# Layer 1 of a two-layer kernel: the last 64 input columns laid as two token halves on the partitions

## The chip, the core and the metric

The kernel runs on one core of one Trainium2 chip, with its engines TensorE (PE, and its weight loads PEld), VectorE (DVE), ScalarE (ACT), GpSimd (POOL) and SyncE (SP, which only issues DMAs here). The metric is the device time of one execution in microseconds (us).

## The reference

The input `x` has 4 sequences of 4096 tokens with 192 columns. A causal convolution with 7 taps comes first (softmax over the taps, one set of taps for each of 8 groups of 24 columns), then two feed-forward layers of width 2048 over all 16384 tokens:

```python
# _attn_ref: w = softmax(weight) over the 7 taps, x padded with 6 zero tokens in front
out = np.einsum('hk,bskhg->bshg', w, x_unf)
# _moe_ref
h = x @ w_in
g = h * np.cos(h)
return (g @ w_out).astype(np.float32)
# _moe2_ref
h = x @ w_in
g = np.where(h > 0.0, h, alpha * (np.exp(np.minimum(h, 0.0)) - 1.0))
return (g @ w_out).astype(np.float32)
```

## The kernel before

Tokens lie on the free axis, in tiles of 512 (`TOK`). Layer 1 runs over 32 tiles, each of 8 *pairs* of 128-wide chunks of the hidden width, layer 2 does the same over 32 tiles; between them the activations go through a tensor in HBM. Every factor is split into a high and a low part, so that a product of float32 precision is made of several matmuls of 128x512. The 192 columns are two parts: *part 0* has columns 0 to 127, on 128 partitions. *Part 1* has the last 64 columns, which lie **twice**, on partitions 0 to 63 and again on 64 to 127; in `xb` the upper copy then becomes the low part of the lower one, so that one matmul takes both.

In one tile, pair r (0 to 7) goes through: `first_product` on PE (10 matmuls into one of three PSUM slots), a range reduction in turns and ACT's absolute value and sine (L501 round on ACT, L608 on DVE, L510 and L518 on ACT), `g` on DVE (L619), `g_hi` on DVE (L360; for r6 and r7 on ACT, L367), `g_lo` on POOL (L372), and `second_product` on PE (10 matmuls, L269 and L275, into `acc_a` and `acc_b`).

The order is written by hand, in steps of one pair on each engine. Step k (1 to 8) of a tile holds the `second_product` of pair k (pair 0 of the next tile for k = 8), the `first_product` three pairs ahead (`LEAD`), and DVE's `g` and `g_hi` two pairs ahead. In steps 2 and 3 (`is_late`) the second product stands before the first one. The input of later tiles is prepared between these:

- SP loads `x` (`load_raw`, L698 and L699, two DMAs), part 1 twice over.
- PE turns it in step 1 (`turn_input`, L430, 8 transposes of 128x128 into the PSUM slot "turn"). That slot's next user is the first product of pair 7.
- ACT copies it to `x_t` in step 2 (`take_input`, L473, L474, L476; `past` keeps the last 6 tokens as the halo of the sequence's next tile).
- DVE makes the convolution, 14 instructions over 512 columns (`mix`, L559 and L562; m counts them, part m % 2, tap m // 2), spread over steps 3 to 8 by `mix_steps = {3: 3, 4: 3, 5: 2, 6: 2, 7: 2, 8: 2}`. In steps 6, 7 and 8 one of the two is of part 0 and one of part 1.
- ACT writes `xa_hi` and `xb` in step 1 of the next tile (`hi_parts`, L298 and L299), POOL `xa_lo` (L304), and DVE the low half of `xb` in step 2 (`lo_part_b`, L310).

A tile's output leaves `acc_b` in step 8 on ACT and step 7 of DVE: ACT copies `y_b_lo` and `y_a` (L317, L318), and DVE adds `y_b` (L338), which waits for `y_b_lo`, between L608 and the `g` of pair 1. `first_product` waits for the `g` of the pair that had its slot before: pair 1's for that of pair 6.

Of the kernel before, what the change touches and what calls it, by code (L numbers as in the profile page):

```python
# [22 lines left out]
F32 = mybir.dt.float32  # L23
# [5 lines left out]
P = 128  # L29
# [49 lines left out]
def mixed_ffn_kernel(nc: bass.Bass, x, weight, w_in1, w_out1, w_in2, w_out2, out):  # L79
# [19 lines left out]
    with ExitStack() as ctx:  # L99
# [193 lines left out]
        def hi_parts(act, s, src_a, src_b, i, t):  # L295
# [122 lines left out]
        def turn_input(pe, i, t):  # L418

            b = t % 2  # L420
            pe.wait_ge(s1.x_loaded[b], i * (BATCH // 2 * 32) + 32 * (t // 2 + 1))
            if not (isinstance(i, int) and i * BATCH + t < 2):
                pe.wait_ge(s1.g_ready, pairs(i, PAIRS * (t - 2) + before1["turn"] + 1))
            elif t == 1:
                pe.wait_ge(x_taken, 3)
            dst = slots[slot1["turn"]]
            for part in range(2):
                for q in range(BLOCKS):
                    src = x_raw[:, b, q * 256 + part * P:q * 256 + (part + 1) * P]
                    mm = pe.transpose(dst[:, part * TOK + q * P:part * TOK + (q + 1) * P], src, ident[:])  # L430
            mm.then_inc(x_turned, 1)

        def pe_layer1(pe):
            pe.wait_ge(ident_ready, 1)
            turn_input(pe, 0, 0)
            turn_input(pe, 0, 1)
            pe.wait_ge(w_lo, FIRST_PIECES)
            pe.sem_inc(s1.g_free, G_BUFS)

            def step(i, c):  # L440
                if c == 2 - LEAD:
                    pe.wait_ge(x_taken, 6)
                if c == 0:
                    pe.wait_ge(w_lo, EARLY_PIECES)
                if is_late(c):
                    second_product(pe, s1, layers[0], i, c)
                if pair_exists(i, c + LEAD):
                    t = (c + LEAD) // PAIRS
                    first_product(pe, s1, layers[0], slot1, before1, i, c + LEAD, x_taken,
                                  tiles(i, t + 3, 3) if tile_exists(i, t + 2) else None)  # L450
                if c >= 0 and pair_exists(i, c) and not is_late(c):
                    second_product(pe, s1, layers[0], i, c)
                t, k = body(c)
                if c >= 1 and k == 1 and tile_exists(i, t + 2):
                    turn_input(pe, i, t + 2)
                if c == 0:
                    pe.wait_ge(w_lo, PIECES)

            return step
# [6 lines left out]

        def take_input(act, i, t):

            turned = slots[slot1["turn"]][:].rearrange("p (a n) -> p a n", a=2)
            act.wait_ge(x_turned, tiles(i, t + 1))  # L470
            if not (isinstance(i, int) and i * BATCH + t == 0):
                act.wait_ge(mix_step, tiles(i, t, MIX))
            act.activation(x_t[:, :, 0:HALO], past[:, t % BATCH], ACT.Copy).then_inc(x_taken, 1)  # L473
            act.activation(x_t[:, :, HALO:], turned, ACT.Copy).then_inc(x_taken, 1)  # L474
            act.wait_ge(x_taken, i * (3 * BATCH) + 3 * t + 1)
            act.activation(past[:, t % BATCH], turned[:, :, TOK - HALO:], ACT.Copy).then_inc(x_taken, 1)  # L476

        def act_layer1(act):
            act.wait_ge(past_zero, 1)
            take_input(act, 0, 0)  # L480

            def hi_of_weights(m):
                wait_stage(act, m)
                act.activation(pieces[m][2], stage_view(m), ACT.Copy, scale=pieces[m][4]).then_inc(w_hi, 1)


            act.wait_ge(taps_step, 3)
            act.activation(taps[:], taps[:], ACT.Exp).then_inc(taps_exp, 1)
            for m in range(EARLY_PIECES):
                hi_of_weights(m)  # L490
            act.wait_ge(mix_step, MIX)
            hi_parts(act, s1, mixed[:, 0, :], mixed[:, 1, :], 0, 0)
            take_input(act, 0, 1)

            def round_turns(i, c):

                if not pair_exists(i, c):
                    return
                n = slot1[c % PAIRS]
                act.wait_ge(s1.h_ready, pairs(i, c + 1))  # L500
                act.activation(phase[:, n, :], slots[n][:],  # L501
                               ACT.Identity, bias=ROUND).then_inc(s1.inner, 1)

            def fold(i, c):

                if not pair_exists(i, c):
                    return
                n = slot1[c % PAIRS]
                act.wait_ge(s1.reduced, pairs(i, c + 1))
                act.activation(phase[:, n, :], phase[:, n, :], ACT.Abs).then_inc(s1.folded, 1)  # L510

            def cosine(i, c):

                if not pair_exists(i, c):
                    return
                n = slot1[c % PAIRS]
                act.wait_ge(s1.folded, pairs(i, c + 1))
                act.activation(phase[:, n, :], phase[:, n, :], ACT.Sin,  # L518
                               bias=math.pi / 2, scale=-TWO_PI).then_inc(s1.func, 1)

            def step(i, c):
                t, k = body(c)
                if c == 2 - LEAD:
                    act.wait_ge(w_lo, EARLY_PIECES)
                if c >= 1 and k == PAIRS:
                    take_output(act, s1, i, t)
                if not is_late(c):
                    round_turns(i, c + LEAD)
                fold(i, c + 2)
                g_hi_on_act(act, s1, i, c + 1)  # L530
                cosine(i, c + 2)
                if is_late(c):
                    round_turns(i, c + LEAD)
                if c < 0:
                    hi_of_weights(EARLY_PIECES + c + LEAD)
                if c >= 1 and k == 1 and tile_exists(i, t + 1):
                    act.wait_ge(mix_step, tiles(i, t + 2, MIX))
                    act.wait_ge(s1.h_ready, pairs(i, PAIRS * t + LEAD))
                    hi_parts(act, s1, mixed[:, 0, :], mixed[:, 1, :], i, t + 1)
                if c >= 1 and k == 2 and tile_exists(i, t + 2):  # L540
                    take_input(act, i, t + 2)
                if isinstance(i, int) and c == SPLIT_STEP:
                    act.wait_ge(s1.h_ready, pairs(i, IT_PAIRS - PAIRS))
                    split_mid(act, 0, 0)

            return step

        def mix(dve, i, t, m):

            part, k = m % 2, m // 2  # L550
            src = x_t[:, part, k:k + TOK]
            w = taps[:, part, k:k + 1]
            if m == 0:
                dve.wait_ge(x_taken, tiles(i, t + 1, 3))
                if not (isinstance(i, int) and i * BATCH + t == 0):
                    dve.wait_ge(s1.x_lo, tiles(i, t))
                    dve.wait_ge(s1.xb_lo, tiles(i, t))
            if k == 0:
                dve.tensor_scalar(mixed[:, part, :], src, w, None, ALU.mult).then_inc(mix_step, 1)  # L559
            else:  # L560
                dve.wait_ge(mix_step, i * (BATCH * MIX) + MIX * t + m - 1)
                dve.scalar_tensor_tensor(mixed[:, part, :], src, w, mixed[:, part, :],  # L562
                                         ALU.mult, ALU.add).then_inc(mix_step, 1)

        def dve_layer1(dve):
            dve.memset(past[:], 0.0).then_inc(past_zero, 1)
# [28 lines left out]

            for m in range(FIRST_PIECES):
                lo_of_weights(m)
            lo_part_b(dve, s1, mixed[:, 1, :], 0, 0)
            for m in range(FIRST_PIECES, EARLY_PIECES):
                lo_of_weights(m)  # L600

# [19 lines left out]
            def step(i, c):  # L621
# [16 lines left out]
                if is_late(c):  # L638
                    reduce_turns(i, c + LEAD)
                if c >= 1 and k == 2 and tile_exists(i, t + 1):  # L640
                    lo_part_b(dve, s1, mixed[:, 1, :], i, t + 1)
                if c < 0:
                    lo_of_weights(EARLY_PIECES + c + LEAD)
                if c < 1:
# [45 lines left out]
        def load_raw(sp, i, t):  # L690
# [2 lines left out]
            step, batch = i + t // BATCH, t % BATCH  # L693
            if not (isinstance(i, int) and i * BATCH + t < 2):
                sp.wait_ge(x_turned, tiles(i, t - 1))
            dst = x_raw[:, b, :].rearrange("p (q d) -> p q d", q=BLOCKS)
            src = x[batch, bass.ds(step * TOK, TOK), :].rearrange("(q p) d -> p q d", p=P)
            sp.dma_start(dst[:, :, 0:D], src).then_inc(s1.x_loaded[b], 16)  # L698
            sp.dma_start(dst[:, :, D:D + DB], src[:, :, P:D]).then_inc(s1.x_loaded[b], 16)  # L699

# [226 lines left out]
```

## Time and profile before

| | |
|---|---|
| median of 3 runs | 2475.25 us (2473.04 to 2479.17) |
| the profiled execution | 2476.28 us, span of its trace 2474.3 us |
| granted TensorE clock, mean over the span | 0.997 |
| busy share of the span | PE 97%, PEld 79%, DVE 68%, ACT 64%, POOL 55% |
| layer 1, 560 to 800 us | PE 235.20 of 240 us, DVE 216.62, ACT 183.18, POOL 132.42 |
| layer 2, 1600 to 1900 us | PE 300.00 of 300 us, DVE 136.63, ACT 161.79, POOL 171.24 |

Matmuls are pipelined and their ends are modelled, so a busy PE is not one at its peak. In layer 2 PE shows no gap; in layer 1 it shows some, and DVE is busy nine tenths of the time.

### The profile page before, as it was taken

Reading aid. Unit: us, or ns where it says so; the run is one execution under the profiler, and the core shown is the slowest. Engines: PE = TensorE matmul, PEld = TensorE weight load, DVE = VectorE, ACT = ScalarE, POOL = GpSimd, SP = SyncE. Lnnn points to the kernel's source line nnn. Section 1 sums busy time; section 2 is a strip of 40 time slices with the busy share of each in tenths; the row PEclk is TensorE's granted clock in tenths of the full one; section 3 lists DMA queues with packets and bytes.
Section 4 is the critical chain, followed back from the end, with each engine's and each line's share of the span. In section 5 each row is a group of like instructions: output and inputs, shape, how many; then the busy total and the mean of one; then the engine's idle time right before and its main releaser. Section 6 shows DMA issues by size and latency. Waiting matters only on the chain.

```text
span 2474.3 us, 31367 instructions
## 1 busy us (share of the span) xinstructions
PE 2403.8 (97%) x10688; PEld 1965.0 (79%) x10688; DVE 1688.4 (68%) x1840; ACT 1595.7 (64%) x1803; POOL 1372.0 (55%) x596
## 2 busy tenths in 40 slices
PE   4999999999999999999899999999999999999999
PEld 3878778787787877877688888888888888888887
DVE  7999898998999989999874444444444444444443
ACT  4777777777777777777675555555555555555554
POOL 2555555555555555555766555555555555555554
PEclk9999999999999999999999999999999999999999
DMA  3010010110101101011200000000000000000000
GB/s 94 16 31 23 22 30 15 30 30 15 30 15 30 30 15 30 15 30 47 57 21 26 30 19 26 30 21 23 30 21 23 30 21 23 30 21 23 30 13 13
DMA packets 77430, 66.56 MB, mean 27 GB/s; under 512 B 25169, under 2 KB 62033, under 8 KB 77393
## 3 DMA queue, kind: packets, MB, share of 16 engines
q1 hardware_dynamic: 77393, 66.09, 9.2%
q8 instruction: 21, 0.34, 0.1%
q14 instruction: 16, 0.13, 0.0%
HBM read 40.90 MB, written 25.17 MB: 27 GB/s over the span
## 4 chain that ended last, share of the span: by engine, by line
PE 72%; DVE 12%; issue 8%; ACT 4%; POOL 3%; DVEq 0%; DMA 0%; POOLq 0%; SPq 0%; ACTq 0%
PE acc_a L269 20%; PE acc_b L275 13%; PE slot L250 8%; PE slot L254 8%; PE slot L253 8%; PE slot L251 8%; PE slot L252 8%; DVE mixed L562 4%; DVE g L619 3%; POOL g_lo L372 3%; DVE g_hi L360 2%; DVE phase L608 2%; ACT phase L510 2%; ACT phase L518 1%; PE slot L799 1%
## 5 line engine op out<-in xcount | busy, mean ns | idle before, releaser
L372 POOL TENSOR_TENSOR g_lo<-g,g_hi 128x1024 fp32r<-128x1024 f32 x512 | 1251.4, 2444 | 1072.9 <-DVE g_hi L360 879.6
L864 DVE SCALAR_TENSOR_TENSOR g<-phase,slot 128x1024 f32<-128x1024 f32 x256 | 312.6, 1221 | 629.3 <-ACT phase L835 611.2
L833 ACT ACTIVATE phase<-slot 128x1024 f32<-128x1024 f32 x256 | 263.4, 1029 | 494.0 <-PE slot L254 494.0
L501 ACT ACTIVATE phase<-slot 128x1024 f32<-128x1024 f32 x256 | 263.4, 1029 | 252.4 <-PE slot L254 250.5
L250 PE MATMUL slot<-xa_hi,in_a_hi 128*128 128x512 f32 x1024 | 403.9, 394 | 12.7 <-DVE g L619 6.7
L253 PE MATMUL slot<-xb,in_b_hi 128*128 128x512 f32 x1024 | 400.0, 391 | 0.0
L251 PE MATMUL slot<-xa_lo,in_a_hi 128*128 128x512 f32 x1024 | 400.0, 391 | 0.0
L252 PE MATMUL slot<-xa_hi,in_a_lo 128*128 128x512 f32 x1024 | 399.8, 390 | 0.0
L254 PE MATMUL slot<-xb,in_b_lo 128*128 128x512 f32 x1024 | 399.5, 390 | 0.0
L619 DVE TENSOR_TENSOR g<-phase,slot 128x1024 f32<-128x1024 f32 x256 | 310.8, 1214 | 86.2 <-ACT phase L518 86.0
L360 DVE CAST g_hi<-g 128x1024 fp32r<-128x1024 f32 x448 | 346.2, 773 | 11.2
L269 PE MATMUL acc_a<-g_lo,out_a_hi 128*128 128x512 f32 x1024 | 321.3, 395 | 29.4 <-POOL g_lo L372 29.3
L608 DVE SCALAR_TENSOR_TENSOR phase<-phase,slot 128x1024 f32<-128x1024 f32 x256 | 307.5, 1211 | 35.7 <-ACT phase L501 35.5
L269 PE MATMUL acc_a<-g_hi,out_a_hi 128*128 128x512 f32 x1024 | 321.9, 395 | 3.2 <-DVE g_hi L360 3.2
L275 PE MATMUL acc_b<-g_lo,out_b 128*128 128x512 f32 x1024 | 316.8, 391 | 0.0
L269 PE MATMUL acc_a<-g_hi,out_a_lo 128*128 128x512 f32 x1024 | 316.0, 390 | 0.0
L275 PE MATMUL acc_b<-g_hi,out_b 128*128 128x512 f32 x1024 | 315.8, 390 | 0.0
L510 ACT ACTIVATE phase<-phase 128x1024 f32<-128x1024 f32 x256 | 269.5, 1053 | 48.7 <-DVE phase L608 48.6
L562 DVE SCALAR_TENSOR_TENSOR mixed<-x_t,taps,mixed 128x512 f32<-128x512 f32 x384 | 297.6, 816 | 0.0
L835 ACT ACTIVATE phase<-phase 128x1024 f32<-128x1024 f32 x256 | 271.5, 1061 | 8.1
L518 ACT ACTIVATE phase<-phase 128x1024 f32<-128x1024 f32 x256 | 271.0, 1058 | 6.1
L269 PEld LDWEIGHTS acc_a<-g_lo,out_a_hi 128*128 128x128 f32 x1024 | 186.1, 188 | 86.4 <-POOL g_lo L372 49.5
(77 smaller groups left out, 2462.5 us busy)
## 6 DMA issues: line engine op xcount, KB each, us to landing
x_raw<-in_x SPq DMA_DIRECT2D x32, 384.0 KB, 3.5
out<-out_t SPq DMA_DIRECT2D x32, 384.0 KB, 2.6
mid<-y_a SPq DMA_DIRECT2D x32, 256.0 KB, 2.0
x_raw<-mid SPq DMA_DIRECT2D x32, 256.0 KB, 2.8
x_raw<-mid SPq DMA_DIRECT2D x64, 128.0 KB, 2.9
x_raw<-in_x SPq DMA_DIRECT2D x32, 128.0 KB, 3.2
mid<-y_b SPq DMA_DIRECT2D x32, 128.0 KB, 2.3
stage<-in_moe_w_out SPq DMA_DIRECT2D x4, 512.0 KB, 4.2
```

The lines of the kernel that those rows point to most:

```text
L250: pe.matmul(dst, lhsT=layer.in_a_hi[:, f], rhs=xa_hi[:, b, :], start=True, stop=False)
L251: pe.matmul(dst, lhsT=layer.in_a_hi[:, f], rhs=xa_lo[:, b, :], start=False, stop=False)
L252: pe.matmul(dst, lhsT=layer.in_a_lo[:, f], rhs=xa_hi[:, b, :], start=False, stop=False)
L253: pe.matmul(dst, lhsT=layer.in_b_hi[:, f], rhs=xb[:, b, :], start=False, stop=False)
L254: mm = pe.matmul(dst, lhsT=layer.in_b_lo[:, f], rhs=xb[:, b, :], start=False, stop=True)
L269: mm = pe.matmul(acc_a[:], lhsT=weights[:, k, :], rhs=src[:, b, n], start=(first and k == 0), stop=(last and k == CHUNKS - 1))
L275: mm = pe.matmul(acc_b[:], lhsT=layer.out_b[:, k, :, :].rearrange("p a d -> p (a d)"), rhs=src[:, b, n], start=(first and k == 0), stop=(l ...
L360: dve.tensor_copy(g_hi[:, c % G_BUFS, :], g[:, c % 2, :]).then_inc(s.g_hi_dve, 1)
L372: pool.tensor_tensor(g_lo[:, c % G_BUFS, :], g[:, c % 2, :], g_hi[:, c % G_BUFS, :].bitcast(F32), ALU.subtract).then_inc(s.g_lo_ready, 1)
L562: dve.scalar_tensor_tensor(mixed[:, part, :], src, w, mixed[:, part, :], ALU.mult, ALU.add).then_inc(mix_step, 1)
L608: dve.scalar_tensor_tensor(phase[:, n, :], phase[:, n, :], ROUND, slots[n][:], ALU.subtract, ALU.subtract).then_inc(s1.reduced, 1)
L619: dve.tensor_tensor(g[:, c % 2, :], phase[:, n, :], slots[n][:], ALU.mult).then_inc(s1.g_ready, 1)
```

## The change

Part 1 of the convolution no longer stands twice on the partitions. Partitions 0 to 63 hold its first 256 tokens and partitions 64 to 127 the second 256, so each of its 7 convolution instructions is 256 columns wide (`WIDE`). For this, `load_raw` loads the 64 columns once, as two halves (three DMAs in place of two); `turn_input` has six transposes in place of eight; `take_input` has six ACT instructions in place of three (the second half's halo comes from the first half's last 6 tokens), and each counts `x_taken` once. `hi_parts1` writes `xb` in three pieces of 64x256 in place of one of 128x512, two of them moved to the other half of the partitions or of the columns, and `lo_part_b1` makes the low half in two pieces of 64x256 in place of one of 64x512. The layer's matmuls, layer 2 and the order of the steps stay.

```diff
+        WIDE = (TOK, TOK // 2)
+        TAKES = 6
...
+        def hi_parts1(act, i, t):
+
+            b, half = t % 2, TOK // 2
+            act.activation(xa_hi[:, b, :], mixed[:, 0, :], ACT.Copy).then_inc(s1.x_hi, 1)
+            act.activation(xb[0:DB, b, 0:half], mixed[0:DB, 1, 0:half], ACT.Copy)
+            act.activation(xb[DB:P, b, half:TOK], mixed[DB:P, 1, 0:half], ACT.Copy)
+            act.activation(xb[0:DB, b, half:TOK], mixed[DB:P, 1, 0:half], ACT.Copy).then_inc(s1.x_hi, 1)
+
+        def lo_part_b1(dve, i, t):
+
+            b, half = t % 2, TOK // 2
+            dve.wait_ge(s1.x_hi, tiles(i, t + 1, 2))
+            dve.tensor_tensor(xb[DB:P, b, 0:half], mixed[0:DB, 1, 0:half], xb[0:DB, b, 0:half].bitcast(F32),
+                              ALU.subtract)
+            dve.tensor_tensor(xb[DB:P, b, half:TOK], mixed[DB:P, 1, 0:half], xb[DB:P, b, half:TOK].bitcast(F32),
+                              ALU.subtract).then_inc(s1.xb_lo, 1)
...
             dst = slots[slot1["turn"]]
-            for part in range(2):
-                for q in range(BLOCKS):
-                    src = x_raw[:, b, q * 256 + part * P:q * 256 + (part + 1) * P]
-                    mm = pe.transpose(dst[:, part * TOK + q * P:part * TOK + (q + 1) * P], src, ident[:])
+            for q in range(BLOCKS + BLOCKS // 2):
+                n = slice(q * P, (q + 1) * P)
+                mm = pe.transpose(dst[:, n], x_raw[:, b, n], ident[:])
             mm.then_inc(x_turned, 1)
...
             act.activation(x_t[:, :, 0:HALO], past[:, t % BATCH], ACT.Copy).then_inc(x_taken, 1)
-            act.activation(x_t[:, :, HALO:], turned, ACT.Copy).then_inc(x_taken, 1)
-            act.wait_ge(x_taken, i * (3 * BATCH) + 3 * t + 1)
-            act.activation(past[:, t % BATCH], turned[:, :, TOK - HALO:], ACT.Copy).then_inc(x_taken, 1)
+            act.activation(x_t[:, 0, HALO:], turned[:, 0:TOK], ACT.Copy).then_inc(x_taken, 1)
+            act.activation(x_t[:, 1, HALO:HALO + half], turned[:, TOK:TOK + half], ACT.Copy).then_inc(x_taken, 1)
+            act.wait_ge(x_taken, i * (TAKES * BATCH) + TAKES * t + 1)
+            act.activation(x_t[DB:P, 1, 0:HALO], turned[0:DB, TOK + half - HALO:TOK + half],
+                           ACT.Copy).then_inc(x_taken, 1)
+            act.activation(past[:, t % BATCH, 0], turned[:, TOK - HALO:TOK], ACT.Copy).then_inc(x_taken, 1)
+            act.activation(past[0:DB, t % BATCH, 1], turned[DB:P, TOK + half - HALO:TOK + half],
+                           ACT.Copy).then_inc(x_taken, 1)
...
             part, k = m % 2, m // 2
-            src = x_t[:, part, k:k + TOK]
+            n = WIDE[part]
+            src = x_t[:, part, k:k + n]
+            dst = mixed[:, part, 0:n]
...
-                dve.scalar_tensor_tensor(mixed[:, part, :], src, w, mixed[:, part, :],
-                                         ALU.mult, ALU.add).then_inc(mix_step, 1)
+                dve.scalar_tensor_tensor(dst, src, w, dst, ALU.mult, ALU.add).then_inc(mix_step, 1)
...
-            dst = x_raw[:, b, :].rearrange("p (q d) -> p q d", q=BLOCKS)
+            dst_a = x_raw[:, b, 0:TOK].rearrange("p (q d) -> p q d", q=BLOCKS)
+            dst_b = x_raw[:, b, TOK:TOK + TOK // 2].rearrange("p (j h d) -> p h j d", j=2, h=2)
             src = x[batch, bass.ds(step * TOK, TOK), :].rearrange("(q p) d -> p q d", p=P)
-            sp.dma_start(dst[:, :, 0:D], src).then_inc(s1.x_loaded[b], 16)
-            sp.dma_start(dst[:, :, D:D + DB], src[:, :, P:D]).then_inc(s1.x_loaded[b], 16)
+            sp.dma_start(dst_a, src[:, :, 0:P]).then_inc(s1.x_loaded[b], 16)
+            for h in range(2):
+                sp.dma_start(dst_b[:, h], src[:, 2 * h:2 * h + 2, P:D]).then_inc(s1.x_loaded[b], 16)
```

On ACT the instructions of steps 1 and 2 of a tile stood like this before: the two of `hi_parts`, the absolute value and sine of pair 4, the round of pair 5, the three of `take_input`, and the absolute value of pair 5.

```order
L298 ACTIVATE xa_hi<-mixed 128x512
L299 ACTIVATE xb<-mixed 128x512
L510 ACTIVATE phase<-phase 128x1024
L518 ACTIVATE phase<-phase 128x1024
L500 REGISTER_ALU
L501 ACTIVATE phase<-slot 128x1024
L470 ISA
L473 ACTIVATE x_t<-past 128x2x6
L474 ACTIVATE x_t<-slot 128x2x512
L475 ISA
L476 ACTIVATE past<-slot 128x12
L510 ACTIVATE phase<-phase 128x1024
```

They now stand like this (from the last two of the three pieces of `xb` on, with new line numbers: L534 and L542 are the absolute value and the sine, L525 the round). Nothing has changed places; the pieces of `hi_parts1` stand ahead of pair 4's absolute value, those of `take_input` ahead of pair 5's.

```order
L308 ACTIVATE xb<-mixed 64x256
L309 ACTIVATE xb<-mixed 64x256
L534 ACTIVATE phase<-phase 128x1024
L542 ACTIVATE phase<-phase 128x1024
L524 REGISTER_ALU
L525 ACTIVATE phase<-slot 128x1024
L488 ISA
L492 ACTIVATE x_t<-past 128x2x6
L493 ACTIVATE x_t<-slot 128x512
L494 ACTIVATE x_t<-slot 128x256
L495 ISA
L496 ACTIVATE x_t<-slot 64x6
```

On DVE, steps 6 and 7 of a tile stood like this before, from the first of step 6's two `mix` instructions to the `g` of pair 1 and the first `mix` of step 7.

```order
L562 SCALAR_TENSOR_TENSOR mixed<-x_t,taps,mixed 128x512
L561 REGISTER_ALU
L562 SCALAR_TENSOR_TENSOR mixed<-x_t,taps,mixed 128x512
L360 CAST g_hi<-g 128x1024
L606 REGISTER_ALU
L608 SCALAR_TENSOR_TENSOR phase<-phase,slot 128x1024
L337 REGISTER_ALU
L338 TENSOR_TENSOR y_b<-acc_b,y_b_lo 64x512
L619 TENSOR_TENSOR g<-phase,slot 128x1024
L561 REGISTER_ALU
L562 SCALAR_TENSOR_TENSOR mixed<-x_t,taps,mixed 128x512
```

Now the second `mix` of each step is 256 wide, and all else is in its old place.

```order
L588 SCALAR_TENSOR_TENSOR mixed<-x_t,taps,mixed 128x512
L587 REGISTER_ALU
L588 SCALAR_TENSOR_TENSOR mixed<-x_t,taps,mixed 128x256
L379 CAST g_hi<-g 128x1024
L631 REGISTER_ALU
L633 SCALAR_TENSOR_TENSOR phase<-phase,slot 128x1024
L356 REGISTER_ALU
L357 TENSOR_TENSOR y_b<-acc_b,y_b_lo 64x512
L644 TENSOR_TENSOR g<-phase,slot 128x1024
L587 REGISTER_ALU
L588 SCALAR_TENSOR_TENSOR mixed<-x_t,taps,mixed 128x512
```

## Rows read from the trace of the kernel before

**Rows 1.** Page, part 4: shares of the chain that ended last, by engine.

```profile
...
PE 72%; DVE 12%; issue 8%; ACT 4%; POOL 3%; DVEq 0%; DMA 0%; POOLq 0%; SPq 0%; ACTq 0%
...
```

**Rows 2.** Waits, 90 to 1140 us: who waited, total us, times, longest.

```profile
...
PE acc_a L269 <- POOL g_lo L372: 20.3, 28, 0.9
...
```

**Rows 3.** Chain that ended last, 560 to 720 us: start us, us, what.

```profile
...
618.03 0.24 PE slot L254
...
634.94 2.40 POOL g_lo L372
...
```

**Rows 4.** Timeline of PE, one tile: start us, us, what, [idle before <-releaser].

```profile
...
595.71 1.04 PE L430 MATMUL slot<-ident,x_raw 128*128 128x128 f32 x8
596.50 0.70 PE L269 MATMUL acc_a<-g_hi,out_a_hi 128*128 128x512 f32 x2
...
598.92 0.73 PE L269 MATMUL acc_a<-g_lo,out_a_hi 128*128 128x512 f32 x2 [0.78 <-POOL g_lo L372]
...
615.83 0.39 PE L250 MATMUL slot<-xa_hi,in_a_hi 128*128 128x512 f32 x1
...
```

**Rows 5.** Timeline of DVE, the same tile.

```profile
...
604.74 1.86 DVE L310 TENSOR_TENSOR xb<-mixed,xb 64x512 fp32r<-64x512 f32 x1
606.93 1.22 DVE L619 TENSOR_TENSOR g<-phase,slot 128x1024 f32<-128x1024 f32 x1 [0.33 <-ACT phase L518]
...
613.56 1.22 DVE L619 TENSOR_TENSOR g<-phase,slot 128x1024 f32<-128x1024 f32 x1 [1.09 <-ACT phase L518]
...
622.19 1.22 DVE L619 TENSOR_TENSOR g<-phase,slot 128x1024 f32<-128x1024 f32 x1 [0.60 <-ACT phase L518]
623.33 1.66 DVE L562 SCALAR_TENSOR_TENSOR mixed<-x_t,taps,mixed 128x512 f32<-128x512 f32 x2
...
626.65 0.67 DVE L338 TENSOR_TENSOR y_b<-acc_b,y_b_lo 64x512 f32<-64x512 f32 x1
627.25 1.20 DVE L619 TENSOR_TENSOR g<-phase,slot 128x1024 f32<-128x1024 f32 x1
...
631.44 1.21 DVE L619 TENSOR_TENSOR g<-phase,slot 128x1024 f32<-128x1024 f32 x1
...
```

**Rows 6.** Timeline of ACT, the same tile.

```profile
...
602.42 1.03 ACT L501 ACTIVATE phase<-slot 128x1024 f32<-128x1024 f32 x1 [2.64 <-PE slot L254]
...
604.74 1.06 ACT L510 ACTIVATE phase<-phase 128x1024 f32<-128x1024 f32 x1 [0.21 <-DVE phase L608]
...
625.96 0.60 ACT L317 ACTIVATE y_b_lo<-acc_b 64x512 f32<-64x512 f32 x1
...
629.44 1.06 ACT L518 ACTIVATE phase<-phase 128x1024 f32<-128x1024 f32 x1
...
```

**Rows 7.** Timeline of POOL, the same tile.

```profile
...
603.64 2.41 POOL L372 TENSOR_TENSOR g_lo<-g,g_hi 128x1024 fp32r<-128x1024 f32 x1
610.36 2.41 POOL L372 TENSOR_TENSOR g_lo<-g,g_hi 128x1024 fp32r<-128x1024 f32 x1 [4.31 <-DVE g_hi L360]
...
```

**Rows 8.** DVE by line and shape: count | busy us, mean ns | idle before.

```profile
...
L562 DVE SCALAR_TENSOR_TENSOR mixed<-x_t,taps,mixed 128x512 f32<-128x512 f32 x384 | 297.6, 816 | 0.0
...
L338 DVE TENSOR_TENSOR y_b<-acc_b,y_b_lo 64x512 f32<-64x512 f32 x32 | 21.6, 675 | 1.5 <-ACT y_b_lo L317 1.5
L332 DVE TENSOR_TENSOR y_b<-acc_b,y_b 64x256 f32<-64x256 f32 x32 | 13.7, 427 | 0.4
...
```

**Rows 9.** ACT by line and shape, same columns.

```profile
...
L474 ACT ACTIVATE x_t<-slot 128x1024 f32<-128x1024 f32 x32 | 32.7, 1021 | 0.0
...
L325 ACT ACTIVATE y_b<-acc_b 64x256 f32<-64x256 f32 x32 | 12.2, 383 | 13.7 <-PE acc_b L275 13.2
...
L473 ACT ACTIVATE x_t<-past 128x12 f32<-128x12 f32 x32 | 6.5, 203 | 1.1 <-PE slot L430 1.1
...
```

**Rows 10.** Timeline of DVE in the first tile.

```profile
...
87.46 0.68 DVE L338 TENSOR_TENSOR y_b<-acc_b,y_b_lo 64x512 f32<-64x512 f32 x1 [0.34 <-ACT y_b_lo L317]
...
```

**Rows 11.** Waits in the start-up, 0 to 80 us.

```profile
...
PE slot L250 <- DVE out_a_lo L593: 3.4, 1, 3.4
...
```

More of the change, by code:

```diff
@@ L420, in turn_input @@
             b = t % 2
-            pe.wait_ge(s1.x_loaded[b], i * (BATCH // 2 * 32) + 32 * (t // 2 + 1))
+            pe.wait_ge(s1.x_loaded[b], i * (BATCH // 2 * 48) + 48 * (t // 2 + 1))
             if not (isinstance(i, int) and i * BATCH + t < 2):
@@ L424, in turn_input @@
             elif t == 1:
-                pe.wait_ge(x_taken, 3)
+                pe.wait_ge(x_taken, TAKES)
             dst = slots[slot1["turn"]]
-            for part in range(2):
-                for q in range(BLOCKS):
-                    src = x_raw[:, b, q * 256 + part * P:q * 256 + (part + 1) * P]
-                    mm = pe.transpose(dst[:, part * TOK + q * P:part * TOK + (q + 1) * P], src, ident[:])
+            for q in range(BLOCKS + BLOCKS // 2):
+                n = slice(q * P, (q + 1) * P)
+                mm = pe.transpose(dst[:, n], x_raw[:, b, n], ident[:])
             mm.then_inc(x_turned, 1)
@@ L441, in step @@
                 if c == 2 - LEAD:
-                    pe.wait_ge(x_taken, 6)
+                    pe.wait_ge(x_taken, 2 * TAKES)
                 if c == 0:
@@ L449, in step @@
                     first_product(pe, s1, layers[0], slot1, before1, i, c + LEAD, x_taken,
-                                  tiles(i, t + 3, 3) if tile_exists(i, t + 2) else None)
+                                  tiles(i, t + 3, TAKES) if tile_exists(i, t + 2) else None)
                 if c >= 0 and pair_exists(i, c) and not is_late(c):
@@ L467, in take_input @@
         def take_input(act, i, t):
-            turned = slots[slot1["turn"]][:].rearrange("p (a n) -> p a n", a=2)
+            turned = slots[slot1["turn"]]
             act.wait_ge(x_turned, tiles(i, t + 1))
@@ L472, in take_input @@
                 act.wait_ge(mix_step, tiles(i, t, MIX))
+            half = TOK // 2
             act.activation(x_t[:, :, 0:HALO], past[:, t % BATCH], ACT.Copy).then_inc(x_taken, 1)
-            act.activation(x_t[:, :, HALO:], turned, ACT.Copy).then_inc(x_taken, 1)
-            act.wait_ge(x_taken, i * (3 * BATCH) + 3 * t + 1)
-            act.activation(past[:, t % BATCH], turned[:, :, TOK - HALO:], ACT.Copy).then_inc(x_taken, 1)
+            act.activation(x_t[:, 0, HALO:], turned[:, 0:TOK], ACT.Copy).then_inc(x_taken, 1)
[6 more added lines that the diff above has]
+                           ACT.Copy).then_inc(x_taken, 1)
         def act_layer1(act):
@@ L491, in act_layer1 @@
             act.wait_ge(mix_step, MIX)
-            hi_parts(act, s1, mixed[:, 0, :], mixed[:, 1, :], 0, 0)
+            hi_parts1(act, 0, 0)
             take_input(act, 0, 1)
@@ L538, in step @@
                     act.wait_ge(s1.h_ready, pairs(i, PAIRS * t + LEAD))
-                    hi_parts(act, s1, mixed[:, 0, :], mixed[:, 1, :], i, t + 1)
+                    hi_parts1(act, i, t + 1)
                 if c >= 1 and k == 2 and tile_exists(i, t + 2):
@@ L550, in mix @@
             part, k = m % 2, m // 2
-            src = x_t[:, part, k:k + TOK]
+            n = WIDE[part]
+            src = x_t[:, part, k:k + n]
+            dst = mixed[:, part, 0:n]
             w = taps[:, part, k:k + 1]
             if m == 0:
-                dve.wait_ge(x_taken, tiles(i, t + 1, 3))
+                dve.wait_ge(x_taken, tiles(i, t + 1, TAKES))
                 if not (isinstance(i, int) and i * BATCH + t == 0):
@@ L558, in mix @@
             if k == 0:
-                dve.tensor_scalar(mixed[:, part, :], src, w, None, ALU.mult).then_inc(mix_step, 1)
+                dve.tensor_scalar(dst, src, w, None, ALU.mult).then_inc(mix_step, 1)
             else:
                 dve.wait_ge(mix_step, i * (BATCH * MIX) + MIX * t + m - 1)
-                dve.scalar_tensor_tensor(mixed[:, part, :], src, w, mixed[:, part, :],
-                                         ALU.mult, ALU.add).then_inc(mix_step, 1)
+                dve.scalar_tensor_tensor(dst, src, w, dst, ALU.mult, ALU.add).then_inc(mix_step, 1)
         def dve_layer1(dve):
@@ L597, in dve_layer1 @@
                 lo_of_weights(m)
-            lo_part_b(dve, s1, mixed[:, 1, :], 0, 0)
+            lo_part_b1(dve, 0, 0)
             for m in range(FIRST_PIECES, EARLY_PIECES):
@@ L640, in step @@
                 if c >= 1 and k == 2 and tile_exists(i, t + 1):
-                    lo_part_b(dve, s1, mixed[:, 1, :], i, t + 1)
+                    lo_part_b1(dve, i, t + 1)
                 if c < 0:
```

## The prediction

> **What bounds the kernel now.** I first asked which layer has room. The table by stage says layer 1: there PE shows gaps and DVE is nearly always busy, while layer 2 has no gap and is not touched. The shares of the chain that ended last come next: after PE's 72% stands DVE with 12%, and DMA and SP's queue have 0% [rows 1]. Then I looked for the place where PE waits. Between 90 and 1140 us one wait recurs: PE waits 28 times, once in a tile, for POOL's `g_lo`, 20.3 us in all [rows 2]. In the timeline of one tile it stands right behind the transposes: PE turns the input at 595.71, goes on at 596.50 with pair 2's second product, and at 598.92 has stood idle for 0.78 us until pair 2's `g_lo` was there [rows 4]. This is step 2, where the second product stands ahead of the first one, so PE has nothing else to do.
>
> Why is that `g_lo` late? The chain, one tile later, says it: it goes from PE's first product of pair 1 at 618.03 to POOL's `g_lo` of pair 2 at 634.94 [rows 3], and DVE's timeline fills the stretch. DVE waits for ACT until 622.19 (the `g` of pair 0, 0.60 idle), and from there on works without a gap: two `mix` instructions at 623.33, `y_b` at 626.65, the `g` of pair 1 at 627.25, the `g` of pair 2 at 631.44 [rows 5]. So DVE starts this run when PE and ACT let it, and the run of steps 6, 7 and 8 is longer than PE's work beside it. Each of these three steps holds one `mix` of part 1. What the change is worth is what it takes from this run, up to the point where something else ends last.
>
> **The narrow mix instructions.** Seven of the fourteen go from 512 to 256 columns. The trace has no 256-wide one, but it has DVE's addition on 64 partitions at both widths: 0.675 us for 512 columns and 0.427 for 256 [rows 8]. 256 columns fewer thus save 0.25 us. From below, an instruction that is all fixed cost would save nothing; from above, one without any fixed cost would save half of the 0.816 that the mean `mix` takes [rows 8], 0.41. I take 0.25, since that pair of rows is the same engine at just these widths.
>
> Not all three savings pass on. In step 6 the `mix` ends 0.25 earlier, but the next instruction but two is `y_b`, and it needs ACT's `y_b_lo`, which ends at 625.96 + 0.60 = 626.56 [rows 6], only 0.09 before DVE begins `y_b`. In the first tile of the layer that wait is already there, 0.34 us [rows 10]. ACT's copy follows PE and ACT's own work and doesn't come earlier. So step 6 is worth 0.09. In step 7 the whole 0.25 counts, because the `g` of pair 2 at 631.44 needs ACT's sine, which ends at 629.44 + 1.06 = 630.50 [rows 6]: 0.94 of room, of which 0.34 is used. Step 8's 0.25 lies behind all waits. Sum: 0.09 + 0.25 + 0.25 = 0.59 us for each tile.
>
> **The two transposes.** Eight take 596.50 - 595.71 = 0.79 us [rows 4], so two are 0.20. They stand ahead of the wait: PE arrives 0.20 earlier and waits that much longer. As long as a wait is left, they are worth nothing. What is left: 0.78 - 0.59 + 0.20 = 0.39 us.
>
> **What ACT gets.** `hi_parts1` replaces one copy by three of 64x256. At 0.383 each [rows 9] they are at most 1.15 us of work, and next to them ACT sits idle for 2.64 us until PE has pair 5's first product [rows 6]. That cover is enough even if nothing were saved on the old copy. Pair 4's `g` comes later by up to that much, but its second product is not due before step 4. `take_input` moves 768 columns in place of 1024, so no more than the old 1.021, and has three small pieces in place of one, so two more of some 0.203 [rows 9]: +0.41 at most. Queued behind is pair 5's absolute value, which already waits 0.21 for DVE [rows 6]; 0.20 is left, and it delays pair 5's `g`, not the run that sets the end. I take both at nothing, and price their loss below.
>
> **The low half of `xb`.** Two instructions of 64x256 replace one of 64x512, which took 1.86 us at 604.74 [rows 5] while POOL was in a `g_lo` from 603.64 to 606.05 [rows 7]: most of it is a wait, and it ended 0.55 us after POOL did. The two halves, at 0.427 each, end 0.85 after it, 0.30 later. Behind it the `g` of pair 5 waits 0.33 for ACT anyway [rows 5]. Zero.
>
> **SP and DMA.** One more DMA a tile, fewer bytes. The loads are issued tiles ahead, and DMA and SP's queue have no share of the chain [rows 1]; zero.
>
> **The sum.** 30 tiles are mixed beside running pairs (tiles 2 to 31): 28 of them end in the waits of [rows 2], the last two in the last pass, where POOL also prepares layer 2's weights; I give them the same price, with nothing to 0.98 as bounds. 30 x 0.59 = 17.7. In the start-up the first two tiles are mixed; PE waits there 3.4 us for DVE at one place [rows 11], and six narrow `mix` instructions lie around it: 6 x 0.25 = 1.5 if all counts, 0 if weights are what DVE waits for. I take 1.0. 2476.28 - 18.7 = 2457.6 for the profiled execution, which ran 1.0 over the median: **2457 us**, 0.75% faster. Its own range: only the last `mix` counts, 30 x 0.25 = 7.5, to all three, 30 x 0.75 + 1.5 = 24, so 2451 to 2468.
>
> **Rivals.**
>
> *The wait vanishes.* If DVE's narrow instructions save more (0.41 each, and POOL's passes then block them less), the `g_lo` comes before PE needs it, and the transposes count too. That is 0.78 + 0.20 = 0.98 us a tile, 30 x 0.98 + 1.5 = 31: 2444 us. For it: the mean `mix` of 0.816 holds some waiting. Against it: `y_b` caps step 6. 13%.
>
> *Nothing is gained.* Another wait takes the place of the one removed: the tail is held by ACT (`y_b_lo`, then the sine of pair 2), or the narrow instruction costs nearly what the wide one did. Under 0.25 a tile: from 2468 to no change, or 2478 if the start-up loses 3 us. Against it: 0.94 us of room at the sine, and the 0.25 between the two widths. 14%.
>
> *Slower, by the port.* In step 2 the second half of `lo_part_b1` could lose to POOL and stand through a whole `g_lo` pass, 2.41 us [rows 7]. That delays the `g` of pair 5, then of pair 6, which now ends at 613.56 + 1.22 = 614.78, 1.05 before PE's first product of pair 1 at 615.83 needs it [rows 4, 5]. A delay of 2.41 would cost PE 1.36 a tile and give back 0.59: 28 x 0.77 = 22 us, 2497. It decides once the delay passes 1.05 + 0.59 = 1.64. Against it: behind that pass POOL has no work for 4.31 us [rows 7]. 9%. The Trainium skill (SBUF — State Buffer, "Who interferes with whom") has the rule for it: a VectorE instruction with two SBUF inputs and a GpSimd one that reads SBUF share a port pair, and whoever starts first keeps it for its whole instruction. This trace agrees: the 64x512 subtraction of 1.86 us ended 0.55 us after POOL's pass [rows 5, 7].
>
> **Chances.** The forecast has 64%. A measurement of this kernel can tell about 0.3%, 7.4 us, from no change. Faster: 64 + 13 = 77%; same 14%; slower 9%. The range takes in the likeliest case, the vanished wait and a little of "nothing": 2442 to 2471.
>
> **What would show it.** The 256-wide `mix` should be about 0.25 us shorter than the 512-wide one. `y_b` on DVE should wait for ACT's `y_b_lo` in nearly every tile, for some 0.1 to 0.2 us. PE's 28 waits for `g_lo` should fall from 20.3 us to about 11. There should be 192 transposes for 256, at no gain of their own. If PE waits at the first product of pair 1, or the run of DVE still ends as late as now, the prediction is wrong.

## The result, and the profile after

The changed kernel takes 2458.13 us (median of 4 runs, 2457.34 to 2459.83) against 2476.46 for the kernel before in the same session. The ratio is 0.9926, with a 95% interval of 0.9914 to 0.9938: 18 us faster, where 2457 us was forecast. Its profiled execution has a span of 2457.1 us (2474.3 before).

The chain of the changed kernel first, by engine and then in order of time; it answers to [rows 1] and [rows 3].

```profile
...
PE 80%; DVE 8%; issue 4%; POOL 3%; ACT 3%; DMA 0%; SPq 0%; DVEq 0%; POOLq 0%; ACTq 0%
...
```

```profile
...
587.21 2.41 POOL g_lo L391
...
613.59 1.03 ACT phase L525
...
616.68 0.61 ACT y_b_lo L336
...
617.92 1.20 DVE g L644
...
625.06 2.42 POOL g_lo L391
...
```

DVE's share has fallen from 12% to 8%. The chain still ends a tile in POOL's `g_lo` of pair 2, and from one `g_lo` (587.21) to the next (625.06) it is 37.85 us. It now leads over ACT's `y_b_lo` (L336) to the `g` of pair 1, as the forecast said of step 6.

The wait of [rows 2] in the changed kernel:

```profile
...
PE acc_a L271 <- POOL g_lo L391: 10.2, 28, 0.7
...
```

28 waits as before, 10.2 us in place of 20.3. In PE's timeline (compare [rows 4]) six transposes take 587.61 - 587.04 = 0.57 us, and the wait behind them is 0.42 in this tile:

```profile
...
587.04 0.82 PE L448 MATMUL slot<-ident,x_raw 128*128 128x128 f32 x6
587.61 0.71 PE L271 MATMUL acc_a<-g_hi,out_a_hi 128*128 128x512 f32 x2
...
589.67 0.73 PE L271 MATMUL acc_a<-g_lo,out_a_hi 128*128 128x512 f32 x2 [0.42 <-POOL g_lo L391]
...
```

DVE's timeline of the same tile, which answers to [rows 5]: the two halves of the low part of `xb`, then the run of steps 6 to 8.

```profile
...
595.70 1.69 DVE L315 TENSOR_TENSOR xb<-mixed,xb 64x256 fp32r<-64x256 f32 x1
597.40 0.42 DVE L317 TENSOR_TENSOR xb<-mixed,xb 64x256 fp32r<-64x256 f32 x1
597.89 1.22 DVE L644 TENSOR_TENSOR g<-phase,slot 128x1024 f32<-128x1024 f32 x1
...
612.93 1.22 DVE L644 TENSOR_TENSOR g<-phase,slot 128x1024 f32<-128x1024 f32 x1 [0.86 <-ACT phase L542]
...
615.99 1.21 DVE L633 SCALAR_TENSOR_TENSOR phase<-phase,slot 128x1024 f32<-128x1024 f32 x1
617.31 0.68 DVE L357 TENSOR_TENSOR y_b<-acc_b,y_b_lo 64x512 f32<-64x512 f32 x1
617.92 1.20 DVE L644 TENSOR_TENSOR g<-phase,slot 128x1024 f32<-128x1024 f32 x1
619.05 1.13 DVE L588 SCALAR_TENSOR_TENSOR mixed<-x_t,taps,mixed 128x512 f32<-128x512 f32 x2
...
621.84 1.21 DVE L644 TENSOR_TENSOR g<-phase,slot 128x1024 f32<-128x1024 f32 x1
...
```

The run starts at 612.93 and reaches the `g` of pair 2 at 621.84, 8.91 us later; before, it was 9.25 ([rows 5], 622.19 to 631.44). Of these 0.34 us, 0.08 come up to the start of `y_b` (4.46 us before, 4.38 now; step 6) and 0.26 behind it (4.79 before, 4.53 now; step 7), where the sum had 0.09 and 0.25. `y_b` starts at 617.31, 0.11 after the instruction in front of it ends (615.99 + 1.21 = 617.20) and 0.03 after ACT's `y_b_lo` does (617.28, below). That is the cap of step 6. It holds in nearly every tile, as the forecast said: over 32 tiles DVE sits idle 4.5 us ahead of `y_b`, where it was 1.5 [rows 8], so some 0.1 us more in each.

```profile
...
L357 DVE TENSOR_TENSOR y_b<-acc_b,y_b_lo 64x512 f32<-64x512 f32 x32 | 21.8, 682 | 4.5 <-ACT y_b_lo L336 1.2
...
```

ACT's timeline (compare [rows 6]): the four pieces of `hi_parts1` and what follows, the last pieces of `take_input`, and `y_b_lo`.

```profile
...
587.93 0.62 ACT L306 ACTIVATE xa_hi<-mixed 128x512 fp32r<-128x512 f32 x1
588.46 0.40 ACT L307 ACTIVATE xb<-mixed 64x256 fp32r<-64x256 f32 x1
588.87 0.41 ACT L308 ACTIVATE xb<-mixed 64x256 fp32r<-64x256 f32 x1
589.30 0.41 ACT L309 ACTIVATE xb<-mixed 64x256 fp32r<-64x256 f32 x1
589.74 1.06 ACT L534 ACTIVATE phase<-phase 128x1024 f32<-128x1024 f32 x1
...
593.17 1.03 ACT L525 ACTIVATE phase<-slot 128x1024 f32<-128x1024 f32 x1 [1.28 <-PE slot L256]
...
595.08 0.17 ACT L496 ACTIVATE x_t<-slot 64x6 f32<-64x6 f32 x1
595.27 0.18 ACT L498 ACTIVATE past<-slot 128x6 f32<-128x6 f32 x1
595.47 0.17 ACT L499 ACTIVATE past<-slot 64x6 f32<-64x6 f32 x1
595.70 1.06 ACT L534 ACTIVATE phase<-phase 128x1024 f32<-128x1024 f32 x1
...
616.68 0.60 ACT L336 ACTIVATE y_b_lo<-acc_b 64x512 f32<-64x512 f32 x1
...
```

Pair 4's absolute value starts 1.81 us after the first piece (587.93 to 589.74), and ACT still sits idle for 1.28 us later on, where it was 2.64. Pair 5's absolute value (595.70) starts 2.53 us after its round in step 2 (593.17); it was 2.32.

The convolution by width, columns as in [rows 8]: 0.519 us against 0.885. The difference of these means is not the price of 256 columns, because the 512-wide rows are now those of part 0 alone.

```profile
...
L588 DVE SCALAR_TENSOR_TENSOR mixed<-x_t,taps,mixed 128x512 f32<-128x512 f32 x192 | 170.0, 885 | 0.0
L588 DVE SCALAR_TENSOR_TENSOR mixed<-x_t,taps,mixed 128x256 f32<-128x256 f32 x192 | 99.6, 519 | 0.0
...
```

One pair of instructions is the better measure. The two of step 7 took 1.40 us before and take 1.13 now (619.05, above): 0.27 less.

```profile
...
628.38 1.40 DVE L562 SCALAR_TENSOR_TENSOR mixed<-x_t,taps,mixed 128x512 f32<-128x512 f32 x2
...
```

For the time of one tile I use the halo copy (`x_t<-past`), which stands once in each tile. The view gives count, duration in ns (min, median, max) and the first and the last start, here from 90 to 1140 us. Before and after:

```profile
...
L473 ACT ACTIVATE x_t<-past x27: 202/203/203, 102.6 to 1103.8; 128x12 f32<-128x12 f32 x27
...
```

```profile
...
L492 ACT ACTIVATE x_t<-past x28: 196/202/203, 101.2 to 1124.5; 128x12 f32<-128x12 f32 x28
...
```

(1103.8 - 102.6) / 26 = 38.51 us a tile before, (1124.5 - 101.2) / 27 = 37.90 after: 0.61 less, where the sum had 0.59.

### The profile page after: what moved, and what is told of

Read it like the earlier page. It is cut to its first block, busy times and chain, and to the rows that moved or that the text cites. A ratio compares the mean times of both kernels' runs of the same rounds, so it can differ in the third digit from the quotient of the medians.

```text
span 2457.1 us, 31505 instructions
## 1 busy us (share of the span) xinstructions
PE 2399.2 (98%) x10624; PEld 1962.6 (80%) x10624; DVE 1646.8 (67%) x1872; ACT 1628.0 (66%) x1963; POOL 1357.5 (55%) x596
## 4 chain that ended last, share of the span: by engine, by line
PE 80%; DVE 8%; issue 4%; POOL 3%; ACT 3%; DMA 0%; SPq 0%; DVEq 0%; POOLq 0%; ACTq 0%
PE acc_a L271 23%; PE acc_b L277 15%; PE slot L252 8%; PE slot L253 8%; PE slot L254 8%; PE slot L255 8%; PE slot L256 8%; POOL g_lo L391 3%; DVE g L644 3%; DVE mixed L588 2%; DVE g_hi L379 2%; DVE phase L633 1%; ACT phase L534 1%; ACT phase L525 1%; ACT y_b_lo L336 1%
## 5 line engine op out<-in xcount | busy, mean ns | idle before, releaser
L525 ACT ACTIVATE phase<-slot 128x1024 f32<-128x1024 f32 x256 | 263.3, 1029 | 199.7 <-PE slot L256 196.1
L633 DVE SCALAR_TENSOR_TENSOR phase<-phase,slot 128x1024 f32<-128x1024 f32 x256 | 307.2, 1210 | 10.9 <-ACT phase L525 10.7
L534 ACT ACTIVATE phase<-phase 128x1024 f32<-128x1024 f32 x256 | 270.1, 1055 | 50.4 <-DVE phase L633 48.0
L542 ACT ACTIVATE phase<-phase 128x1024 f32<-128x1024 f32 x256 | 270.9, 1058 | 6.1
L588 DVE SCALAR_TENSOR_TENSOR mixed<-x_t,taps,mixed 128x512 f32<-128x512 f32 (+1 forms) x384 | 254.0, 702 | 0.0
```

What stands on the lines that cost most here:

```text
L633: dve.scalar_tensor_tensor(phase[:, n, :], phase[:, n, :], ROUND, slots[n][:], ALU.subtract, ALU.subtract).then_inc(s1.reduced, 1)
```

## The experiments

Times are medians, each with the ratio to the kernel before of the same session and its interval; tile times are worked out as above.

**Only the narrow convolution** (`conv_only`). Six of part 1's seven instructions become narrow; the first one, in step 3, stays wide.

```diff
+        NARROW = (3, 5, 7, 9, 11, 13)
...
-            src = x_t[:, part, k:k + TOK]
+            n = TOK // 2 if m in NARROW else TOK
+            src = x_t[:, part, k:k + n]
+            dst = mixed[:, part, 0:n]
...
-                dve.scalar_tensor_tensor(mixed[:, part, :], src, w, mixed[:, part, :],
+                dve.scalar_tensor_tensor(dst, src, w, dst,
```

> The kernel before, with the six part-1 instructions of taps 1 to 6 cut to 256 columns and nothing else changed; the convolution of part 1 is left undone for the second 256 columns. The tail theory (the narrow instructions shorten DVE's run of steps 6 to 8, and all the rest of the change is hidden): PE's 28 waits for g_lo fall, the tile goes from 38.47 to about 37.87 us, and the kernel takes 2456 to 2461 us, as much as the whole change. The rival (the transposes, the smaller loads or ACT's pieces have a share in the gain): clearly slower than the changed kernel, 2464 us or more, with transposes at 0.20 us for each of 30 tiles.

Measured: 2455.25 us, ratio 0.9912 (0.9898 to 0.9926); a tile takes (1121.6 - 98.2) / 27 = 37.90 us.

```profile
...
L474 ACT ACTIVATE x_t<-past x28: 202/202/203, 98.2 to 1121.6; 128x12 f32<-128x12 f32 x28
...
```

To the hundredth the tile time of the whole change. The narrow instructions are the whole gain in a tile; transposes, loads and ACT's pieces add and cost nothing there. The kernel is even some 2 us faster than the changed one, and its first halo copy in this view stands 3.0 us earlier. Since that start also differs by 4 us between the two kernels below that change one or three instructions (100.8 and 104.8), I don't assign those 2 us.

**Eight transposes again** (`eight_turns`): the changed kernel with

```diff
+            for q in range(BLOCKS + BLOCKS // 2, 2 * BLOCKS):
+                mm = pe.transpose(dst[:, q * P:(q + 1) * P], x_raw[:, b, 0:P], ident[:])
```

> The changed kernel with two more transposes a tile, into columns of the slot that nothing reads. The tail theory: no change within 2 us of 2458, because PE gets 0.20 us later to a wait that still holds 0.4 us; the waits for g_lo fall by some 0.2 us each. The rival (every PE instruction of this nearly full engine costs its time): 30 x 0.20 = 6 us more, 2464 us.

Measured: 2457.37 us, 0.9923 (0.991 to 0.9937), a tile 37.90 us. PE's timeline shows where the two go:

```profile
...
587.28 0.82 PE L448 MATMUL slot<-ident,x_raw 128*128 128x128 f32 x6
587.94 0.38 PE L450 MATMUL slot<-ident,x_raw 128*128 128x128 f32 x2
588.08 0.71 PE L271 MATMUL acc_a<-g_hi,out_a_hi 128*128 128x512 f32 x2
...
589.89 0.74 PE L271 MATMUL acc_a<-g_lo,out_a_hi 128*128 128x512 f32 x2 [0.19 <-POOL g_lo L391]
...
```

The eight take 588.08 - 587.28 = 0.80 us, and the wait falls to 0.19. As expected: worth nothing as long as the wait is left.

**One step alone** (`only_step8`, `only_step6`, `early_three`): the first edit with `NARROW = (13,)`, `(9,)` and `(3, 5, 7)`.

> The kernel before with only the last part-1 instruction (step 8) at 256 columns; the second half of part 1 lacks that tap. The tail theory: 0.25 to 0.27 us a tile, 7 to 8 us, 2468 us. The rival (what counts is DVE's total load, a seventh of the gain for a seventh of the work): 2.5 us, 2474 us.

> The kernel before with only step 6's part-1 instruction at 256 columns; the second half of part 1 lacks that tap. The tail theory with the cap by y_b_lo: 0.09 us a tile at most, 1 to 3 us, and DVE's y_b begins to wait for ACT's y_b_lo by some 0.15 us in nearly every tile. The rival (no cap; the whole run shifts): 0.25 us a tile, 7 to 8 us, as in step 8.

> The kernel before with only the part-1 instructions of steps 4 and 5 (three of them) at 256 columns; the second half of part 1 lacks those taps. The tail theory: nothing, within 2 us of the kernel before, since DVE waits for ACT at the start of step 6 either way and only waits longer, 0.60 us becoming about 0.85. The rival (DVE's total load counts): three of seven narrow instructions, 7 us.

Measured: step 8 alone 2466.63 us, 0.996 (0.9946 to 0.9974); step 6 alone 2472.58, 0.9983 (0.9974 to 0.9992); steps 4 and 5 alone 2474.4, 0.9991 (0.9981 to 1.0). These kernels are 10.2, 4.2 and 2.1 us faster than the kernel before of their sessions, each a little past the most that I expected. 30 tiles at the savings below give 8.4, 2.4 and 0.3; the further 2 us of each are not in the tile times and were not followed. The tile times are sharper than the medians, with the scatter of the start-up left out. Step 8 and step 6:

```profile
...
L474 ACT ACTIVATE x_t<-past x28: 201/202/203, 101.1 to 1133.2; 128x12 f32<-128x12 f32 x28
...
```

```profile
...
L474 ACT ACTIVATE x_t<-past x27: 202/202/203, 104.8 to 1103.9; 128x12 f32<-128x12 f32 x27
...
```

38.23 us for step 8 (0.28 less than before), 38.43 for step 6 (0.08 less), and in the same way (1101.7 - 100.8) / 26 = 38.50 for steps 4 and 5 (0.01 less). One narrow instruction is worth 0.28 us at the end of the run, a third of that where `y_b_lo` caps it, and three are worth nothing where DVE waits anyway. There the idle time in front of pair 0's `g` grew from 0.60 us to 0.86, as expected:

```profile
...
620.36 1.22 DVE L621 TENSOR_TENSOR g<-phase,slot 128x1024 f32<-128x1024 f32 x1 [0.86 <-ACT phase L519]
...
```

DVE's total load as the cause falls with this.

**The cap** (`y_b_later`): the changed kernel with

```diff
-                if c >= 1 and k == PAIRS - 1:
-                    take_output_b(dve, s1, i, t)
                 activation(i, c + 2)
+                if c >= 1 and k == PAIRS - 1:
+                    take_output_b(dve, s1, i, t)
```

> The changed kernel with DVE's y_b placed behind the g of pair 1 in step 7. The cap theory: y_b's wait of some 0.11 us for y_b_lo goes, step 6's saving passes on, and a tile takes about 0.1 to 0.17 us less, 3 to 5 us: 2453 to 2455 us; PE's second product of the next tile's pair 0, which needs y_b, still has it in time. The rival (the cap is not y_b_lo, or PE now waits for y_b): no gain, 2457 us or more.

Measured: 2452.0 us, 0.9907 (0.9891 to 0.9922), a tile (1116.8 - 98.8) / 27 = 37.70 us.

```profile
...
L492 ACT ACTIVATE x_t<-past x28: 197/202/203, 98.8 to 1116.8; 128x12 f32<-128x12 f32 x28
...
```

0.20 us a tile come free, about what the cap had held back of step 6 (0.28 - 0.08) and a little more than I expected. DVE's rows show where. In the changed kernel `y_b` starts 1.32 us after the L633 in front of it (615.99 to 617.31); here the `g` that stands there starts 1.13 after it, 0.19 less:

```profile
...
611.08 1.21 DVE L633 SCALAR_TENSOR_TENSOR phase<-phase,slot 128x1024 f32<-128x1024 f32 x1
612.21 1.21 DVE L644 TENSOR_TENSOR g<-phase,slot 128x1024 f32<-128x1024 f32 x1
...
```

I had counted only the 0.11 us in which DVE stands idle, and not that an instruction which doesn't wait starts before the one ahead has ended (1.21 long, 1.13 apart). So the cap is `y_b_lo`.

**Away from the tail** (`mix_early`, `mix_early_8turns`): the changed kernel with

```diff
-        mix_steps = {3: 3, 4: 3, 5: 2, 6: 2, 7: 2, 8: 2}
+        mix_steps = {3: 3, 4: 4, 5: 4, 6: 1, 7: 1, 8: 1}
```

and once more with the two added transposes.

> The changed kernel with the fourteen convolution instructions dealt 3, 4, 4, 1, 1, 1 over steps 3 to 8 in place of 3, 3, 2, 2, 2, 2. The tail theory: DVE's run of steps 6 to 8 loses one instruction in each step, g_lo comes before PE needs it, the waits of 0.4 us vanish, and a tile takes 37.3 to 37.5 us: 2442 to 2448 us. The rival (steps 4 and 5 get too full, DVE is late for the g of pair 0 or for what ACT needs, and a new wait takes the place): 2455 us or more.

> The same dealing of the convolution with two more transposes a tile, into columns that nothing reads. The tail theory: with the wait gone PE itself sets the pace, and the two transposes cost their 0.20 us in each of 30 tiles, 6 us over the kernel with six; where they cost nothing in the changed kernel. The rival (transposes are hidden in any case): the same time as with six.

Measured: 2453.56 us, 0.991 (0.9895 to 0.9925), and with eight transposes 2452.19, 0.9908 (0.9893 to 0.9923); the tiles take 37.78 and 37.79 us. A tile gained 0.12 us where I had expected 0.4 to 0.6, so the time lies between the theory's and the rival's, and the transposes still cost nothing. PE's timeline says why: the second product of pair 2 no longer waits (588.64), but that of pair 6 does (609.47).

```profile
...
588.64 0.62 PE L271 MATMUL acc_a<-g_lo,out_a_hi 128*128 128x512 f32 x2
...
609.47 0.73 PE L271 MATMUL acc_a<-g_lo,out_a_hi 128*128 128x512 f32 x2 [0.26 <-POOL g_lo L391]
...
```

The chain behind the new wait is this one:

```profile
...
587.50 0.62 ACT xa_hi L306
588.12 0.31 ACT xb L307
588.44 0.42 ACT xb L308
588.87 0.42 ACT xb L309
589.31 1.07 ACT phase L534
...
606.74 2.69 POOL g_lo L391
609.47 0.73 PE acc_a L271 x2
...
```

It starts at ACT's four pieces of `xa_hi` and `xb`, which hold up pair 4's absolute value, and goes on to ACT's `g_hi` of pair 6 and POOL:

```profile
...
605.53 1.05 ACT L386 ACTIVATE g_hi<-g 128x1024 fp32r<-128x1024 f32 x1
...
```

```profile
...
606.74 2.68 POOL L391 TENSOR_TENSOR g_lo<-g,g_hi 128x1024 fp32r<-128x1024 f32 x1 [3.71 <-ACT g_hi L386]
...
```

POOL's pass, too, takes 2.68 us in place of the usual 2.41, while DVE works on the four convolution instructions of step 4. The rival was right that a new wait takes the place, but neither of the two suspects it named was at the head of that chain. In this dealing DVE also stands idle ahead of `y_b` for some 0.8 us a tile (21.5 us in 27 times), so `y_b_lo` caps the shorter run, too.

**ACT's pieces behind pair 4's sine** (`hi_later`, `mix_early_hi_later`, `mix_early_hi_later_8turns`): the call goes from the end of step 1 into step 2,

```diff
                 cosine(i, c + 2)
+                if c >= 1 and k == 2 and tile_exists(i, t + 1):
+                    act.wait_ge(mix_step, tiles(i, t + 2, MIX))
+                    act.wait_ge(s1.h_ready, pairs(i, PAIRS * t + LEAD))
+                    hi_parts1(act, i, t + 1)
                 if is_late(c):
                     round_turns(i, c + LEAD)
```

in the changed kernel, in the new dealing, and there with eight transposes.

> The changed kernel with ACT's four pieces of xa_hi and xb moved from ahead of pair 4's absolute value and sine to behind them. The theory that ACT's pieces are hidden in the changed kernel: no change within 2 us of 2457, a tile stays at 37.90 us, since nothing that they delay is waited for. The rival (the three pieces of xb already cost something there): 1 to 2 us of ACT's time come off the path, 5 us or more in all, 2452 us or less.

> The dealing 3, 4, 4, 1, 1, 1 of the convolution together with ACT's pieces behind pair 4's sine. Without the second edit PE waited anew, for g_lo of pair 6, and the chain led back to ACT's pieces of xb. If they are that new bound: the wait at pair 6 goes, a tile takes 37.3 to 37.4 us in place of 37.78, and the kernel 2440 to 2444 us. If it is only DVE's four instructions in step 4 that hold pair 6 up: no gain over 2453 us.

> The same with two more transposes a tile into columns that nothing reads. If no wait of PE is left in a tile, the transposes cost what PE takes for them at last: 0.1 to 0.2 us a tile, 3 to 6 us over the kernel without them, where they cost nothing in the changed kernel and under the dealing alone. If another wait is left: the same time as without.

Measured: 2458.9 us, 0.9924 (0.991 to 0.9938), a tile 37.90: nothing, so ACT's pieces are hidden in the changed kernel. With the dealing 2441.1 us, 0.9859 (0.9843 to 0.9874), a tile (1073.0 - 99.5) / 26 = 37.44 (this view is from 90 to 1105 us):

```profile
...
L492 ACT ACTIVATE x_t<-past x27: 212/213/214, 99.5 to 1073.0; 128x12 f32<-128x12 f32 x27
...
```

So the pieces were the new bound. POOL's longer pass was not: in this kernel it still takes 2.63 us (599.48 to 602.11), and PE's matmuls no longer wait for it. With eight transposes 2442.02 us, 0.9862 (0.9846 to 0.9878), a tile 37.45: still free. My 3 to 6 us did not come, because a small delay at pair 6's `g_lo` was left and took them up: PE's weight loads wait for it 27 times, 9.5 us in all, with six transposes, and 7 times, 1.3 us, with eight (90 to 1100 us).

**Three bounds at once** (`all_later`): `hi_later` and `y_b_later` together, and the dealing `{3: 3, 4: 3, 5: 4, 6: 2, 7: 1, 8: 1}`.

> The changed kernel with the convolution dealt 3, 3, 4, 2, 1, 1, ACT's pieces behind pair 4's sine, and y_b behind the g of pair 1. Each of the three takes away one of the bounds found (the run of steps 7 and 8, ACT's pieces, y_b_lo), with no step of DVE fuller than four narrow and wide instructions: 2439 to 2444 us, the fastest of these. If y_b now comes too late for PE's second product of pair 0, PE waits there and it is slower than the kernel with two of the edits.

Measured: 2433.73 us (2432.96 to 2435.35), 0.9829 (0.9815 to 0.9843), a tile (1104.4 - 99.5) / 27 = 37.22: 5 us below the range that I expected, and the fastest of all.

```profile
...
L492 ACT ACTIVATE x_t<-past x28: 212/213/215, 99.5 to 1104.4; 128x12 f32<-128x12 f32 x28
...
```

Between 90 and 1100 us PE waits for no `g_lo` there, except for 1.0 us before weight loads. Which of the two new edits gave the last 0.22 us a tile was not separated. Nor was it tried what the two transposes would cost in this kernel; PE spends 0.80 - 0.57 = 0.23 us on them, and `mix_early_hi_later_8turns`, which has them and hardly waits either, takes 0.23 us a tile more (37.45 against 37.22). That fits the price, but the two kernels differ in more than the transposes.

## Why the prediction was right, point by point

- **The place.** Right: the run of DVE in steps 6 to 8. `conv_only` has the same tile time as the whole change.
- **The narrow instruction, 0.25 us.** A little low: 0.28 from step 8 alone, 0.27 between the pairs of step 7. The means differ by more (0.885 - 0.519 = 0.37), but they are of different instructions, and the tile counts only what shortens the run.
- **Step 6, 0.09 us by the cap.** Right: 0.08 alone, and 0.20 came free when `y_b` was moved. Step 7 was not run alone; what is left for it is 0.61 - 0.28 - 0.08 = 0.25, the forecast, and in DVE's timeline it is 0.26.
- **The wait that is left, 0.39 us a tile.** Right: 10.2 / 28 = 0.36. So neither the rival in which the wait vanishes nor the one in which nothing is gained came.
- **The transposes at nothing.** Right, and for the reason given; the wait took up the two that were put back.
- **ACT's pieces at nothing.** Right in this kernel: moving them changed nothing. The three pieces take 588.46 to 589.74, 1.28 us, a little over the 1.15 that I had as their most: each lasts 0.40 to 0.41 in place of 0.383, and they don't overlap. The cover of 2.64 held them. Pair 5's absolute value comes 2.53 - 2.32 = 0.21 later after its round, the 0.20 that I worked out, but the last piece of `take_input` isn't alone in this: it ends at 595.64, and DVE's L633, which that absolute value needs too and which starts at 594.46, ends at 595.67. I hadn't seen this second way, from ACT's pieces over pair 4's `g` to DVE. In `hi_later`, where DVE is done 0.24 us ahead, the delay is still 0.20, so the pieces alone make it too. But the cover is one wait deep: with the run shortened further, these pieces set the end.
- **The low half of `xb`.** Right: it ends at 597.82, 0.71 us after POOL's pass (594.70 + 2.41 = 597.11), where I had 0.85, and pair 5's `g` starts at 597.89. The slower rival, a second pass of POOL between the two halves, did not come: they start 1.70 apart with one pass in the first.
- **The sum.** 30 tiles x 0.59 + 1.0 = 18.7 against 17.2 between the two spans. 27 tiles at 0.61 are 16.4. The first halo copy comes 1.4 us earlier, about the 1.0 of the start-up, though its scatter is larger than that. Together that is already 17.8, so the end of the layer gave some back, where I had put 2 x 0.59 and allowed for nothing. POOL's `g_lo` rows show it: one of pair 2 starts at 1179.06 before and at 1159.80 now, 19.3 earlier, and the one two tiles later at 1262.27 and 1245.09, only 17.2 earlier. Why these two tiles lost 2.1 us was not followed. That the total came within 1.5 us is thus in part luck: the tiles gave a little more than priced, the end less.

## What to carry to other kernels

Find the stretch in which the late engine runs without a gap, and count what a change takes out of that stretch only: a shorter instruction there was worth all its time, and three elsewhere nothing. Within the stretch, go through every instruction's other input, since one of them caps what passes on. And work that is hidden is hidden by the present wait: take that away and look again at all that was priced at nothing, as the next bound here was the change's own small copies.

## What the runs showed of the hardware

ACT's copies overlap their neighbours only sometimes. `xa_hi` lasts 0.62 us and the next piece starts 0.53 after it. But from piece to piece of `xb`, where input or output begins at another partition than in the instruction ahead, each starts only when the last has ended (0.40 to 0.42 long, 0.41 to 0.44 apart), and so do the small halo copies (0.17 to 0.18 long, 0.19 to 0.20 apart). That the start partition is the reason is what these rows suggest; no run tested it by itself. One row bounds it: in `hi_later` the last halo copy, which reads PSUM from partition 64 on, lasts 0.17 us (595.87), and the absolute value behind it, which reads SBUF from partition 0 on, starts 0.08 after it. So another partition in another memory did not hold it.
